# Unread TensorE products in a routing stage: 1, 1 and 4 instead of 2, 2 and 6

### Which function is being tuned?

```python
# attention: batch 4, heads 8, sequence 576, head size 64
ret = (scale * q @ k.T) * Dmat;  x = ret @ v            # x becomes 2304 x 512
# dense layer: d_ff 1536
xn = x / rms * rms_g
x = (silu(xn @ w_gate) * (xn @ w_val)) @ w_out
# experts: 8, d_ff 1024
logits = x @ w_gate
e_idx = argmax(logits, axis=1)
gate_w = softmax(logits)[n, e_idx]
eom = sigmoid(x @ w_output_gate)
for e in range(8):
    mask = e_idx == e
    out[mask] = gate_w * eom[:, e] * (relu(x[mask] @ w1[e]) @ w2[e])
```

### Which lines change?

The numbers of products at the three places go from 2, 2 and 6 to 1, 1 and 4. Nothing else is changed.

```diff
-WARM = (2, 2, 6)
+WARM = (1, 1, 4)
```

### What does the profiler show before the change?

One profiled execution on the slowest core, in us unless ns is written; L12 is line 12 of the kernel. 1 busy time (PEld: TensorE's weight loads), 2 busy tenths in 40 slices (PEclk: granted clock), 3 DMA queues, 4 the chain that ended last, 5 costly groups with the idle time before them and its releaser, 6 DMA issues.

```text
span 867.1 us, 14621 instructions
## 1 busy us (share of the span) xinstructions
PE 827.2 (95%) x5277; PEld 742.3 (86%) x5277; DVE 331.4 (38%) x602; ACT 332.7 (38%) x624; POOL 285.3 (33%) x239
## 2 busy tenths in 40 slices
PE   6998999999999999999999999977999999999993
PEld 5887899999999999999999998746888888888883
DVE  2477234342222222232222222352555455455452
ACT  3565334233242223233222223612545545545542
POOL 2569244644232322333232221074121221221221
PEclk9999999999999999999999999988999999999998
DMA  8983211221122122412212230323554564465461
GB/s 301 301 302 106 73 62 48 73 73 47 63 73 73 36 73 73 135 47 73 73 38 72 73 117 1 126 69 68 159 191 154 156 191 157 151 195 158 153 195 60
DMA packets 43160, 99.45 MB, mean 115 GB/s; under 512 B 6913, under 2 KB 8067, under 8 KB 43110
## 3 DMA queue, kind: packets, MB, share of 16 engines
q1 hardware_dynamic: 37750, 87.39, 30.9%
q0 software_dynamic: 4944, 10.96, 4.3%
q10 hardware_dynamic: 432, 0.63, 0.2%
HBM read 89.50 MB, written 10.40 MB: 115 GB/s over the span
## 4 chain that ended last, share of the span: by engine, by line
PE 90%; issue 3%; POOL 2%; DVE 2%; ACT 1%; DMA 1%; SPq 0%; POOLq 0%; ACTq 0%; DVEq 0%
PE banks L1124 16%; PE banks L1125 16%; PE banks L1126 16%; PE banks L1156 6%; PE banks L1154 6%; PE banks L1155 6%; PE banks L1297 5%; PE banks L1298 5%; PE banks L1299 5%; PE banks L1051 1%; PE banks L1089 1%; PE banks L1075 1%; PE banks L1271 1%; PE banks L1194 1%; POOL ssum L414 1%
## 5 line engine op out<-in xcount | busy, mean ns | idle before, releaser
L427 POOL TENSOR_TENSOR wL<-wraw,wH 128x1024 fp32r<-128x1024 f32 x72 | 137.6, 1912 | 294.0 <-ACT wH L890 178.8
L1124 PE MATMUL banks<-xnH,wH 128*128 128x384 f32 x576 | 194.4, 337 | 1.4 <-DVE hid L644 1.4
L1126 PE MATMUL banks<-xnH,wL 128*128 128x384 f32 x576 | 194.2, 337 | 0.0
L1125 PE MATMUL banks<-xnL,wH 128*128 128x384 f32 x576 | 194.0, 337 | 0.0
L642 DVE TENSOR_TENSOR hv<-sig,banks 128x384 f32<-128x384 f32 x72 | 39.9, 554 | 281.4 <-PE banks L1126 281.4
L879 ACT ACTIVATE hidH<-hid 128x384 fp32r<-128x384 f32 x72 | 37.9, 527 | 205.6 <-DVE hid L644 205.6
L1124 PEld LDWEIGHTS banks<-xnH,wH 128*128 128x128 f32 x576 | 108.1, 188 | 4.9 <-issue 1.7
L1125 PEld LDWEIGHTS banks<-xnL,wH 128*128 128x128 f32 x576 | 108.1, 188 | 3.2
L1126 PEld LDWEIGHTS banks<-xnH,wL 128*128 128x128 f32 x576 | 108.0, 188 | 0.0
L1156 PE MATMUL banks<-wH,hidL 128*128 128x512 f32 x216 | 85.6, 396 | 0.0
L1154 PE MATMUL banks<-wH,hidH 128*128 128x512 f32 x216 | 85.0, 394 | 0.5 <-DVE hidL L646 0.5
(11 more groups left out here) (154 smaller groups left out, 1245.2 us busy)
## 6 DMA issues: line engine op xcount, KB each, us to landing
wraw<-w_moe SPq DMA_DIRECT2D x132, 256.0 KB
wraw<-w_moe SPq DMA_DIRECT2D x36, 768.0 KB, 4.4
vr<-v_rows SPq DMA_DIRECT2D x15, 320.0 KB, 4.8
qt<-q_t SPq DMA_DIRECT2D x16, 288.0 KB, 5.3
y_rows<-y_sb SPq DMA_DIRECT2D x6, 768.0 KB, 6.6
kt<-k_t SPq DMA_DIRECT2D x15, 288.0 KB, 4.2
kr<-k_rows SPq DMA_DIRECT2D x16, 256.0 KB, 3.3
mask<-c_mask SPq DMA_DIRECT2D x4, 160.0 KB, 5.8
```

The costliest lines, as they stand in the source:

```text
L427: nc.gpsimd.tensor_tensor(wL[:, p, c0:c1], wraw[:, p, c0:c1], wH[:, p, c0:c1].bitcast(F32), ALU.subtract).then_inc(s_l, 1)
L1124: mm(out_ap, wh, xh, start=first, stop=False)
L1125: mm(out_ap, wh, xl, start=False, stop=False)
L1126: return mm(out_ap, wl, xh, start=False, stop=last)
```

### What were the times without the change?

| quantity | value |
|---|---|
| median of 3 runs | 866.41 us (865.43 to 868.35) |
| the profiled execution: its time, its span | 868.8 us, 867.1 us |
| TensorE matmul busy | 827.2 us, 95% of the span |
| VectorE, ScalarE, GpSimd busy | 331.4, 332.7, 285.3 us |
| share of TensorE in the chain that ended last | 90% |
| mean granted TensorE clock | 0.985 of full speed |

### What was expected?

TensorE is busy for 95% of the span, but the routing stage was taken as one serial chain across TensorE, VectorE, GpSimd and a gather. Sum: 866.4 - 1.25 + 0.1 = 865.2 us, range 863.7 to 866.9.

### Did it help?

Run time stayed within half a per cent, down by 0.42%.

| | kernel before | changed kernel |
|---|---|---|
| median, first comparison (6 and 6 runs) | 867.13 us (865.21 to 868.38) | 863.45 us (861.19 to 865.04) |
| ratio to before, 95% interval | | 0.9958 [0.9938, 0.9979] |
| span of the profiled execution | 867.1 us | 862.0 us |

Three of the six runs of before are the ones from which the forecast took its 866.4 us. A ratio here is not the quotient of the two medians, so the two can differ a little.

The account below looks back on a forecast made before the run.

Parts of the forecast that it names:

- The time starts from 866.4 us: Whole kernel: time of the kernel before, 866.4 us, from which the forecast subtracted its gain.
- ScalarE's 9.54 us wait at the start of the expert loop: After ScalarE's last xgH copy: claimed to start with the loop, move with everything before it and hide the first expert products.
- Nearly all of VectorE's 1.47 us wait for the count matmuls goes: First group, routing stage: with one product TensorE is free at about 563.2, so about 1.4 us of VectorE's wait goes.
- GpSimd's earlier work caps the gain at about 1.25 us: Before slot_i: GpSimd had 1.28 us of idle time, limiting the gain towards the gathers to about 1.25 us.
- half of 3.50 us for one product, about 1.7: First group: four records (two products) last 3.50 us, so one product is about 1.7 us at that moment's clock.
- The second and third groups are worth 0: Second group ends 1.91 us before TensorE resumes, third 0.33 us before the first gather lands; neither on the path, gain 0.
- 0.1 us lost to a lower clock at the transposes: Before the transposes: fewer products leave more idle time, so these may run at a lower clock; loss 0.1 us.
- It becomes faster, by 1.15 us: Whole kernel: 866.4 us goes to 865.2 us; chance 0.84 within 0.3%, 0.1 faster by more than that.

Follow-up runs that it names:

- the second (2.4 us): The changed kernel (1, 1 and 4), unchanged, measured again beside the kernel before: 863.62 us against 865.97, ratio 0.997 [0.9952, 0.9989].

### Why was the prediction wrong in size?

**The main cause of the measured outcome.** The kernel became faster because the counts of the tokens come sooner: from the one-hot matrix to slot_i, the slot numbers, it was 4.20 us in the trace of before and 3.12 us in that of the change. The change takes one product away from in front of the count matmuls, and these stand at the head of the chain that sets the end: counts, slot_i, GpSimd's 18 record scatters (about 1.28 us each, with the first gathers among them), the read of the records, the gather of the next block, and TensorE's transposes of that block. From slot_i to the issue of the last scatter it was 28.4 to 29.5 us in all nine traces with 18 scatters, and from the first finished rows to the end 240.5 to 240.7 us, so a shift of slot_i is passed on. The transposes waited 2.6 to 4.0 us for the gather in seven of these nine, 6.9 us with the first group doubled, and not at all in the first trace of before.

Two experiments bear the chain out. With 12 of the 18 scatters TensorE's wait was gone and the kernel took 860.03 us against 865.97 (ratio 0.9933 [0.991, 0.9955]). With the first group doubled to four products it took 868.30 against 865.97 (1.0025 [1.0006, 1.0044]). So a delay of the counts is paid at the end. With the second and third groups cut alone the ratio was 1.0013 [0.9995, 1.0032], and with them removed wholly beside a cut first group the time stayed within 1 us of the kernel that kept them: they are worth nothing that could be measured. The first group cut alone, in two comparisons, gave 0.9983 [0.9967, 1.0] and 0.9994 [0.9977, 1.0012]: the right way, but not clear of noise.

**What a product of the first group costs.** It costs nothing or much, by the clock that TensorE has when it starts. From the start of the one-hot matrix to the start of slot_i the ten traces show:

| counts of products, and how long the first group took | one-hot matrix to slot_i |
|---|---|
| 2, 2, 6 (first trace of before), 3.50 us | 4.20 us |
| 2, 2, 6 with twelve record scatters, 3.78 us | 4.82 us |
| 2, 2, 6 (second trace of before), 1.98 us | 2.87 us |
| 2, 1, 4, 1.98 us | 2.87 us |
| 1, 1, 4 (first trace of the change), 2.08 us | 3.12 us |
| 1, 2, 6 (two traces), 2.08 us in both | 2.92 us, 2.87 us |
| 1, 1, 4 (second trace of the change), 1.12 us | 2.88 us |
| 1, 0, 0, 1.64 us | 2.88 us |
| 4, 2, 6, 3.70 us | 4.31 us |

Where nothing waits for the count matmuls it is 2.87 us. Two products exceed that only at the low clock, then by 1.33 to 1.95 us; one product never exceeded it by more than 0.25 us. So by these traces the change is worth 1.1 to 1.9 us in an execution with a slow first group and nothing in one with a fast group. Two of the four traces with two products had a slow one, which would make 0.5 to 1.0 us on average (an estimate from few traces). The clock at that place was low in the first trace of before (granted 0.50) and high in its second (1.00), with TensorE equally busy in the 20 us ahead of it. The Trainium skill, in "TensorE: Matmul & The Clock Gate", Part 1, says that the number of slow matmuls at the start of one kernel differs from run to run. The two traces of the unchanged kernel show such a difference in the middle of one: 3.50 and 1.98 us for the same four records.

**How large the gain is.** The 3.7 us of the first comparison did not come back. The four later comparisons of a kernel with one product in the first group gave ratios of 0.997, 0.9983, 0.9994 and 0.9995, on average 1.25 us, which is about the forecast; only the first of these is clear of noise. The kernel before had medians of 867.1, 863.7, 866.0 and 863.1 us in its four comparisons, while every kernel with the first group cut stayed between 862.7 and 863.6. The medians of 863.7 and 863.1 were measured on one chip and that of 866.0 on another, so the level of before may move with the chip, with how often the clock is low, or by the spread of the executions alone; the runs don't separate these. The kernels with a cut group differ less: 863.6 us on the second chip, 862.7 to 863.6 us on the first. On which chip the 867.1 us was measured isn't recorded.

Point by point:

- *The time starts from 866.4 us.* This step failed, and it is what put the result outside the range 863.7 to 866.9. The 866.4 us was the median of three runs. In the three later sets of runs the unchanged kernel had medians of 863.7, 866.0 and 863.1 us, and single runs from 857.8 to 868.6 us. With 864.5 us, the median of its 82 runs in all four comparisons, the same sum gives 863.3 us, and 863.45 was measured.
- *ScalarE's 9.54 us wait at the start of the expert loop belongs to the kernel, starts with the loop, and moves with everything before it.* This is the step of the mechanism that failed. The wait was absent from all nine other traces, the unchanged kernel's second trace among them. It was an event of one execution and hid the chain that runs in the others: TensorE never waited for the next gather in that trace, while it waited 3.47 us in that of the change. The 5.1 us between the two spans is 1.37 us ahead of the one-hot matrix, where nothing was changed, 1.08 us of the change, and 2.71 us behind slot_i, where the missing wait and the new one stand against each other.
- *Nearly all of VectorE's 1.47 us wait for the count matmuls goes; GpSimd's earlier work caps the gain at about 1.25 us.* The mechanism was right and the trace gave 1.08 us. The forecast took half of 3.50 us for one product, about 1.7; the one left took 2.08 us at the low clock, and 0.38 us of the wait stayed. It also took the price from one execution at the low clock as fixed. It is 0 in others.
- *The second and third groups are worth 0.* Right. The reason given for the third, that the gather and not the group releases the transposes, fits that trace. It did not see that the transposes of the first tokens are off the chain: TensorE idled 6.5 us before them with these groups removed, and the time stayed.
- *0.1 us lost to a lower clock at the transposes.* No run shows it: with both groups removed the time stayed within 1 us, so the path there has room for it.
- *It becomes faster, by 1.15 us.* The direction was right for the reason given. That 1.15 us is close to the average of the later comparisons is in part luck, as it joins a price of one slow execution to a path that was not seen.

**What stays open.** The first comparison (3.7 us) and the second (2.4 us) are more than the 1.1 to 1.9 us that a slow first group explains in the traces. The interval of the second [0.9952, 0.9989] takes in 1.1 to 1.9 us; that of the first [0.9938, 0.9979] takes in only 1.8 us and more. The rest may be the spread of the executions, since the median of the unchanged kernel moved by 4.0 us between comparisons, or ScalarE's wait, whose frequency ten traces don't give. What causes that wait isn't known. The Trainium skill, in "Runtime: NRT & Kernel Launch", section "Instruction fetch mechanics", says that a taken branch to code that isn't at hand stalls the engine for a fetch. The wait does fall on ScalarE's entry into a loop, but the trace has no packet of an instruction queue while it lasted, from 582.86 to 592.40 us. Packets of one such queue lie at 581 and 595 us there, and at 579 and 582 us in the second trace of the same kernel; whether the later one came late or was asked for late, the trace doesn't say.

### What carries over to other kernels?

A filler product costs what stands behind it in program order, at the clock of that moment: price it at both clocks, and keep it shorter than the work that it hides under at the slower one. Take the starting time of a forecast from enough runs to know their spread, or forecast the difference alone. Before a wait in one trace is used as a fixture of the program, take a second trace of the same program; a long wait whose releaser reads "remote" or "issue" may be an event that hides the real chain. Where a stage sends data out through a queue and reads it back later, follow that chain as well, even if nobody waits for it in the trace at hand.

### What did the runs show of the hardware?

The last record scatter took very different times to land, by GpSimd's wait before the read-back: 4.7 to 8.7 us over nine traces with all eighteen scatters, and 3.76 us with twelve. That is on the chain, so it alone can move an execution by some microseconds, and its spread is larger than the 1.9 us that the change could give. Waiting for the records to be read back took GpSimd another 1.5 to 3.9 us. In the same program, behind the same two short gaps of TensorE (about 0.65 and 0.75 us), four filler records took 3.50 us in one execution and 1.98 us in another, at granted clocks of 0.50 and 1.00. A wait of 2.6 to 6.9 us for the gather was followed by matmuls at the low clock (granted 0.50 in the trace of the change); from these transposes to the first finished rows it was then 8.0 to 9.5 us instead of 6.6.
